# q and k copied by column blocks in DRAM and turned by transposes of 128 partitions, in a chunked attention with two MLPs

### What does this kernel compute?

```python
q_c = q.reshape(B, H, nc, chunk, D)              # k_c and v_c alike, chunk = 64
scores = scale * np.matmul(q_c, k_c.transpose(0, 1, 2, 4, 3))
scores = scores - np.max(scores, axis=-1, keepdims=True)
attn = np.exp(scores)
attn = attn / (np.sum(attn, axis=-1, keepdims=True) + 1e-09)
out = np.matmul(attn, v_c)
x = out.transpose(0, 2, 1, 3).reshape(B * S, H * D)
r = np.maximum(x @ w_in, 0.0);  x = (r * r) @ w_out              # first MLP
h = x @ w_in2                                                    # second MLP
g = np.where(h >= 1, h, np.where(h <= -1, 0.0, (h + 1) ** 2 / 4))
out = g @ w_out2
```

### Which lines change?

From group 12 on, q and k are no longer loaded from the inputs. Batches 2 to 7 of q and k are first copied within DRAM to a new tensor, in which each block of 32 columns lies by itself: eight copies for a batch, issued by SyncE between the loads of the groups 7 to 11. Group 12's load waits for all 48 copies. A load then brings each column block to the 32 partitions on which it is wanted after the turn (eight DMAs of 32 partitions in place of four of 64), and four transposes of 128 partitions turn a group. Tokens of a chunk come out by even and odd; v is loaded in that order, and the turn of the probabilities undoes it for the queries.

```diff
+SECOND_HALF = {8: ((4, 0, 2),), 9: ((4, 2, 4),), 11: ((5, 0, 2),), 12: ((5, 2, 4),)}
...
+            {0: ((2, 0, 2),), 1: ((2, 2, 4),), 3: ((3, 0, 2),), 4: ((3, 2, 4),), **SECOND_HALF})
+
+FIRST_IN_BLOCKS = 12
...
+    qk_dram = nc.dram_tensor("qk_by_block", [4, 2 * HP, B * S, BLK], F32).ap()
+    qk_rows = qk_dram.rearrange("w m (c t s) e -> c w t m (s e)", t=BLK, s=2)
...
             def load_qk(g, par):
...
+                if past(g, FIRST_IN_BLOCKS):
+                    if isinstance(g, int) and g < FIRST_IN_BLOCKS + 4:
+                        sp.wait_ge(qk_rearranged, 8 * DMA * (B - FIRST_BATCH))
+                    for j in range(2):
+                        for wid in range(4):
+                            sp.dma_start(qk_blocks[wid * BLK:(wid + 1) * BLK, par, :, j, :],
+                                         qk_rows[2 * g + j, wid]).then_inc(qk_blocks_loaded[par], DMA)
+                    return
...
+                    if past(g, FIRST_IN_BLOCKS):
+                        for s in range(2):
+                            at = j * CHUNK + s * BLK
+                            sp.dma_start(v_in[at:at + BLK, par, :].rearrange("t (h d) -> t h d", d=D),
+                                         v_blocks[c // CPB, c % CPB].rearrange("(t s) h d -> s t h d", s=2)[s]).then_inc(
+                                             v_blocks_loaded[par], DMA)
+                        continue
...
+            def rearrange_qk(b):
+
+                for a, x in ((0, q), (1, k)):
+                    blocks = x[b].rearrange("(hp r) s (w e) -> r w hp s e", r=2, e=BLK)
+                    for r in range(2):
+                        for w in range(2):
+                            sp.dma_start(qk_dram[2 * r + w, a::2, b * S:(b + 1) * S, :],
+                                         blocks[r, w]).then_inc(qk_rearranged, DMA)
...
             for g in range(6, 10):
                 load_qk(g + 1, (g + 1) % 2)
                 load_v(g, g % 2)
+                rearrange_qk(FIRST_BATCH + g - 6)
             store(1, mid[0])
             load_qk(11, 1)
             load_v(10, 0)
+            rearrange_qk(B - 2)
+            rearrange_qk(B - 1)
             load_qk(12, 0)
...
+            def turn_blocks(t, k, par, begin, end):
+
+                n = GROUPS * (t + 1) + k
+                if begin == 0:
+                    dve.wait_ge(qk_blocks_loaded[par], QK_BLOCK_DMAS * DMA * (2 * t + k // 2 - 3))
+                    dve.wait_ge(scored, n - 1)
+                for hp in range(begin, end):
+                    last = nc.vector.transpose(turned_in(par)[:, hp, :, :].rearrange("p a n -> p (a n)"),
+                                               qk_blocks[:, par, 2 * hp:2 * hp + 2, :, :].rearrange("p m j n -> p (m j n)"))
+                if end == HP:
+                    last.then_inc(qk_turned, 1)
...
+                    queries = slice(tok % 2, None, 2) if past(n, FIRST_IN_BLOCKS) else slice(tok % 2 * BLK, (tok % 2 + 1) * BLK)
```

More of the change, by code:

```diff
@@ L48 @@
               {1: (0, 0), 2: (0, 1), 3: (1, 0), 4: (1, 1), 9: (2, 0), 10: (2, 1), 11: (3, 0), 12: (3, 1)})
-SECOND_HALF = {7: ((4, 0, 6),), 8: ((4, 6, 9),), 9: ((4, 9, 12),), 10: ((4, 12, 16),), 11: ((5, 0, 4),), 12: ((5, 4, 8),),
-               13: ((5, 8, 13),), 14: ((5, 13, 16),), 15: ((6, 0, 6),)}
+SECOND_HALF = {8: ((4, 0, 2),), 9: ((4, 2, 4),), 11: ((5, 0, 2),), 12: ((5, 2, 4),)}
 QK_TURNS = ({1: ((1, 3, 8),), 2: ((1, 8, 12),), 3: ((1, 12, 16),), 4: ((2, 0, 3),), 5: ((2, 3, 8),), 6: ((2, 8, 12),),
@@ L55 @@
              5: ((3, 6, 11),), 6: ((3, 11, 16),), **SECOND_HALF},
-            {0: ((2, 6, 9),), 1: ((2, 9, 12),), 2: ((2, 12, 16),), 3: ((3, 0, 4),), 4: ((3, 4, 8),), 5: ((3, 8, 13),),
-             6: ((3, 13, 16),), **SECOND_HALF})
+            {0: ((2, 0, 2),), 1: ((2, 2, 4),), 3: ((3, 0, 2),), 4: ((3, 2, 4),), **SECOND_HALF})
+FIRST_IN_BLOCKS = 12
 PRODUCTS = ((("quarter", 0, 0), ("quarter", 0, 0), 4, True),
@@ L109, in build_program @@
     V_DMAS = 2
+    QK_BLOCK_DMAS = 2 * 4
+    V_BLOCK_DMAS = 2 * 2
     EARLY_V_DMAS = 3
@@ L115, in build_program @@
     HALF = TILE // 2
+    FIRST_BATCH = FIRST_IN_BLOCKS * GROUP // S
+    assert FIRST_BATCH + 6 == B
     assert HP == KT and 2 * D == P and DM == TILE and FT == 16 and TILES % 2 == 1
@@ L155, in build_program @@
         v_in = v_and_probs[:, 0:2, :]
+        qk_blocks = shared[:, 0:4 * TILE].rearrange("p (i m j n) -> p i m j n", i=2, m=2 * HP, j=2)
         qk_t = shared[:, 4 * TILE:6 * TILE].rearrange("p (hp a n) -> p hp a n", hp=HP, a=2)
@@ L192, in build_program @@
         last_v_loaded = sem("last_v_of_group_3_loaded")
+        qk_rearranged = sem("qk_rearranged")
+        qk_blocks_loaded = [sem(f"qk_blocks_loaded{i}") for i in range(2)]
+        v_blocks_loaded = [sem(f"v_blocks_loaded{i}") for i in range(2)]
         q_turned, k_turned, q_copied, k_copied, qk_turned, scored, headed = map(
@@ L795, in heads @@
             def heads(n, place):
-                pe.wait_ge(v_loaded[n % 2], V_DMAS * DMA * (n // 2 - 1))
+                if past(n, FIRST_IN_BLOCKS):
+                    pe.wait_ge(v_blocks_loaded[n % 2], V_BLOCK_DMAS * DMA * (n // 2 - FIRST_IN_BLOCKS // 2 + 1))
+                else:
+                    pe.wait_ge(v_loaded[n % 2], V_DMAS * DMA * (n // 2 - 1))
                 turned = probs_t(0 if n < PAIRS else n % 2)
@@ L1270, in copy_last_of_acc @@
                 nc.vector.tensor_copy(stage[:, 3, :], acc[:, 3, :]).then_inc(acc_dve, 1)
+            def turn_blocks(t, k, par, begin, end):
[8 more added lines that the diff above has]
+                    last.then_inc(qk_turned, 1)
             def turn(t, k, par, begin, end):
                 n = GROUPS * (t + 1) + k
+                if past(n, FIRST_IN_BLOCKS):
+                    turn_blocks(t, k, par, begin, end)
+                    return
                 if begin == 0:
@@ L1367, in turn_probs @@
                 for tok in (2 * part, 2 * part + 1):
+                    queries = slice(tok % 2, None, 2) if past(n, FIRST_IN_BLOCKS) else slice(tok % 2 * BLK, (tok % 2 + 1) * BLK)
                     for wid in range(2):
                         at = part * CHUNK + wid * BLK
-                        last = nc.vector.transpose(probs_t(slot)[at:at + BLK, :, tok % 2 * BLK:(tok % 2 + 1) * BLK],
+                        last = nc.vector.transpose(probs_t(slot)[at:at + BLK, :, queries],
                                                    heads[tok * BLK:(tok + 1) * BLK, :, wid * BLK:(wid + 1) * BLK])
```

### Where does the old version spend its time?

The page is one execution under the profiler, slowest core; times in us unless marked ns, Lnnn a source line. Parts: engine busy times, 40 slices in busy tenths (PEclk is TensorE's granted clock), DMA queues, the critical chain, the costliest instruction groups (busy, mean ns, idle before and its releaser), DMA issues.

```text
span 1596.6 us, 26225 instructions
## 1 busy us (share of the span) xinstructions
PE 1584.9 (99%) x9582; PEld 1323.3 (83%) x9582; DVE 1090.3 (68%) x2044; ACT 762.5 (48%) x1722; POOL 249.4 (16%) x322
## 2 busy tenths in 40 slices
PE   8999999999999999999999999999999999999999
PEld 6888888888888888888887888888888888888887
DVE  5778776667667666663146777777777777777765
ACT  5554444444344444433455454545454545555543
POOL 5644031120404010000342000000000000000000
PEclk9999999999999999999999999999999999999999
DMA  8634131231313221200435353434353433444341
GB/s 192 142 90 120 34 112 52 65 92 41 119 24 109 54 79 35 67 15 7 139 96 182 106 159 106 145 94 158 106 157 107 135 120 118 130 132 132 106 132 54
DMA packets 174508, 162.11 MB, mean 102 GB/s; under 512 B 117280, under 2 KB 123424, under 8 KB 172080
## 3 DMA queue, kind: packets, MB, share of 16 engines
q0 software_dynamic: 44448, 96.54, 20.3%
q1 hardware_dynamic: 127280, 63.26, 14.3%
q10 hardware_dynamic: 2656, 0.66, 0.2%
HBM read 133.17 MB, written 27.26 MB: 100 GB/s over the span
## 4 chain that ended last, share of the span: by engine, by line
PE 98%; DVE 1%; DMA 0%; ACT 0%; issue 0%; ACTq 0%; DVEq 0%
PE banks L704 25%; PE banks L708 25%; PE banks L634 24%; PE banks L688 14%; PE banks L691 7%; PE banks L804 1%; PE banks L816 1%; DMA shared<-in_k_dram 0%; PE banks L645 0%; DVE prob_sum L1319 0%; PE banks L792 0%; DVE score_max L1293 0%; ACT hidden_in_parts L1135 0%; DVE prob_sum_inverse L1345 0%; DVE hidden_raw L1478 0%
## 5 line engine op out<-in xcount | busy, mean ns | idle before, releaser
L708 PE MATMUL banks<-w_out_split,hidden_split 128*128 128x512 f32 x1728 | 441.8, 391 | 1.2 <-DVE hidden_split L1499 1.2
L704 PE MATMUL banks<-hidden_split,w_out_split 128*128 128x512 f32 x1728 | 418.0, 391 | 0.0
L634 PE MATMUL banks<-x_t_split,w_in_split 128*128 128x512 f32 x1716 | 409.3, 389 | 0.0
L704 PEld LDWEIGHTS banks<-hidden_split,w_out_split 128*128 128x128 f32 x1728 | 322.5, 188 | 67.7 <-issue 0.3
L634 PEld LDWEIGHTS banks<-x_t_split,w_in_split 128*128 128x128 f32 x1716 | 321.9, 188 | 66.8
L708 PEld LDWEIGHTS banks<-w_out_split,hidden_split 128*128 128x128 f32 x1728 | 303.8, 188 | 49.5 <-issue 1.3
L1062 ACT ACTIVATE banks<-banks 128x512 f32<-128x512 f32 x144 | 84.6, 587 | 376.6 <-PE banks L634 375.8
L1391 DVE TENSOR_TENSOR hidden_split<-banks,hidden_split 128x512 fp32r<-128x512 f32 x144 | 99.6, 692 | 210.6 <-ACT banks L1067 209.7
L1135 ACT COPY hidden_in_parts<-banks 128x512 f32<-128x512 f32 x288 | 169.0, 587 | 140.4 <-PE banks L691 139.0
L688 PE MATMUL banks<-x_t_split,w_in_split 128*128 128x512 f32 x720 | 225.0, 394 | 0.0
L1466 DVE TENSOR_TENSOR hidden_in_parts<-banks,hidden_in_parts 128x512 f32<-128x512 f32 x216 | 149.4, 692 | 82.8 <-ACT hidden_in_parts L1135 58.1
(11 more groups left out here) (101 smaller groups left out, 1347.7 us busy)
## 6 DMA issues: line engine op xcount, KB each, us to landing
w_in_split<-w_in_sums_split POOLq DMA_DIRECT2D x72, 1024.0 KB, 5.5
mlp_out_t<-stage SPq DMA_DIRECT2D x9, 1024.0 KB, 3.9
v_and_probs_t<-mlp_out_t SPq DMA_DIRECT2D x9, 1024.0 KB, 4.8
shared<-in_q_dram SPq DMA_DIRECT2D x68, 128.0 KB, 3.0
shared<-in_k_dram SPq DMA_DIRECT2D x68, 128.0 KB, 3.1
v_and_probs_t<-in_v_dram SPq DMA_DIRECT2D x66, 128.0 KB, 3.1
w_in_sums_split<-stage POOLq DMA_DIRECT2D x16, 512.0 KB, 3.0
out_dram<-stage SPq DMA_DIRECT2D x8, 1024.0 KB, 6.6
```

Of the source, the lines that this page charges most:

```text
L634: last = nc.tensor.matmul(h_ps[:, bank, :], w_in[:, kt, w, cols], x_t[:, par, x, kt, :], start=(kt == 0 and w == HI and x == HI), stop=(kt ...
L704: last = nc.tensor.matmul(acc[:, j, :], w_out[:, of_w, w, cols], hid[:, half, x, :], start=first, stop=end)
L708: last = nc.tensor.matmul(acc[:, j, :], hid[:, half, w, cols], w_out[:, of_w, x, :], start=first, stop=end)
```

### How fast was the old version?

| | |
|---|---|
| time, median of 3 runs | 1597.95 us (1597.56 to 1598.29) |
| the profiled execution | 1598.39 us, span 1596.6 us |
| TensorE busy | 1584.9 us (99%) |
| VectorE busy | 1090.3 us (68%) |
| ScalarE busy | 762.5 us (48%) |
| GpSimd busy | 249.4 us (16%) |
| DMA packets | 174,508, of them 117,280 under 512 bytes; 162.11 MB |
| share of TensorE in the chain that ended last | 98% |

### What was expected?

TensorE was taken to bound the kernel where the change acts, with nothing to gain; copying until 635 us, 462 us after 173, added to 1598 us gave 2060, less a little: 2050 us, range 1640 to 2200 us.

### What happened to the run time?

Change in run time: +15.7%.

The changed kernel takes 1848.42 us (median of 4 runs, 1847.77 to 1849.18), the kernel before 1598.03 us on the same chip: a ratio of 1.157, 95% interval 1.155 to 1.158. The profiled execution has a span of 1845.7 us, 249.1 us more than before's 1596.6.

The account below looks back on a forecast made before the run.

Parts of the forecast that it names:

- the four engines: DRAM copies of q and k: outermost count four on both sides, so each copy falls to four DMA engines, 27,648 pieces each.
- Nothing to gain: Wide transposes: they free 5.2 us of VectorE in each of 24 groups, none on the path, as TensorE bounds there.
- The way of the loss: Group 12's load waits for all copies, VectorE turns it first at 173 us, TensorE's next lo part behind: 462 us late.
- the price of a piece of 128 bytes: In the DRAM copies: 21.0 ns each, estimated from packets of 256 bytes and more; on four engines 581 us.
- the same sum: Copying from 54 to 635 us ends 462 us after 173; added to 1598 us, 2060 us, less a little: 2050.
- The upper end of the range: Kernel time of 2200 us, said to hold four engines on the copies at up to 27 ns a piece.
- The rival: Copies: all sixteen engines share the pieces, 145 us each, backlog ending near 205, some 35 us late, 1633 us; about 1 in 4.

### Why was the prediction right, and where its size was off?

**The cause.** The changed kernel is 250.4 us slower because each of its 48 copies within DRAM runs on four DMA engines, so that the copying takes until 416 us, while VectorE wants the first group that needs it at 173 us. The forecast, 2050 us in a range of 1640 to 2200, rested on the four engines, and the measured 1848.4 us lies inside. With the tokens as the outermost count of the copies in place of the 4 head pairs, and the same 128-byte pieces, the kernel took 1618.9 us; with each copy cut in two, of 2 head pairs each, it took 2172.7 us. A copy of 2304 pieces took 6.73 us with 4 outermost, and a half copy of 1152 pieces 6.77 us with 2: both are 576 pieces an engine, if the outermost count is the count of engines. In the Trainium skill, page "DMA: Bandwidth & Descriptors", section "Why a DMA increments its semaphore by 16 and not by 1", the engine count is the largest up to 16 that divides both outermost counts; the times with 4 and 2 outermost agree. With 576 outermost, for which that rule gives sixteen engines, a copy took 2.4 us, not a quarter of 6.73: at the pace of the four, its 125 GB/s are the work of more than eleven engines, so many engines are shown and exactly sixteen are not.

**Nothing to gain.** The forecast had TensorE as the bound and the freed VectorE time as worthless. VectorE did 130.7 us less, and from the slice in which the changed kernel first turns group 12 to the end it took 1424.2 us in place of 1423.6 us. With only the copies and the wait for them added to the kernel before, old transposes and old loads kept, it took 1852.9 us: the turning and the loading have no part in the loss.

**The way of the loss.** The forecast had group 12's load behind all copies and VectorE standing at its first turn, with TensorE behind it. That turn came at 421.5 us, where the kernel before was at 173.0 us, a delay of 248.5 us for a span longer by 249.1 us. The forecast called 173.0 us the first turn of group 12 in the kernel before. It is not: six of that group's transposes stand one slice earlier on VectorE's timeline.

```profile
163.96 2.68 DVE L1284 STREAM_TRANSPOSE shared<-shared 32x256 f32<-32x256 f32 x6
```

The changed kernel's table leaves that place out and begins at the later one, so 173.0 us was the right measure, though not for the reason given. What the forecast did not tell: most of the standing is earlier. VectorE waited 90.8 us for group 12 but 156.3 us for groups before it that are loaded as ever, since their loads queue behind copies. By the trace it made no difference for the end, as the delay is set by when the copies are done.

**The step that was off** is the price of a piece of 128 bytes, taken as 21.0 ns on each of four engines, so 581 us of copying and 462 us of delay. It measured 11.7 ns (6.73 us for 576 pieces), so 48 copies are 323 us. The 21.0 ns were the mean time for which a packet was on record in a stretch of the kernel before, where most packets had 256 bytes. The copies' own packets were on record for 18.0 ns each: 15,970 of them hold 38.2% of sixteen engines' 47 us between 353 and 400 us. But 15,970 in 47 us on four engines follow each other at 11.8 ns. So about 3.0 ns of the error came from the other kind of packets, and 6.2 ns from taking the time on record for the distance between packets. With 11.7 ns the same sum (time before, start of the copies, their length, less the 173 us) would have given 1598 + 54 + 323 - 173 = 1802 us. The copies ended about 39 us later than that sum has it (416 in place of 377 us), and 5.5 us more passed until VectorE turned the group. Other transfers ran beside them, as the queues of the changed kernel show between 60 and 110 us:

```profile
q1 hardware_dynamic: 14163, 1.81, 28.9%
q0 software_dynamic: 1200, 3.93, 27.1%
```

The copies, all that q1 held there, moved at 36 GB/s, in place of 43 where they ran alone. The upper end of the range was said to hold four engines at up to 27 ns a piece; by the forecast's own sum 27 ns give some 2220 us, and 2200 us are 26 ns.

**The rival**, to which the forecast gave 1 in 4, was that sixteen engines share the copies as they stand, 1633 us. The changed kernel took 1848.4 us, so they do not. With the tokens outermost, the kernel that comes nearest to it took 1618.9 us. There too the price was lower than 21.0 ns, 16.4 ns if there were sixteen engines, but higher than the 11.7 ns of four engines, so that the delay did not go away.

### What carries over to other kernels?

Look at the outermost count of a DMA before its bytes: the same pieces took 6.7 us with 4 outermost and 2.4 us with 576, by a permutation of the access pattern alone. A long copy in the queue that also feeds the kernel holds everything behind it, so ask for each load after it when it is wanted, not only for the one that reads the copy. And a share of DMA time divided by packets says how long a packet is on record, not how far apart packets follow: it was 18.0 ns for a distance of 11.8 ns with four engines, and 13.4 ns for 16.3 ns with the tokens outermost (165 to 184 us, counted as sixteen engines). A pace is packets over time, in a stretch where the queue is full.

### What did the runs show of the hardware that was not expected?

- Pieces of 128 bytes from DRAM to DRAM followed each other at 11.7 ns on an engine, alike with two engines at work (22 GB/s) and with four (43 GB/s), but at 16.4 ns with the tokens outermost, counted as sixteen engines, beside the kernel's other transfers. Long pieces of 24 KB made 24 GB/s an engine on four, 2.2 times the rate. The Trainium skill's page "DMA: Bandwidth & Descriptors", section "Specifications", has about 27 GiB/s an engine (29 GB/s); the 24 GB/s lie below it.
- SyncE is held while copies of 2304 short pieces drain: an issue behind others took 6.73 us (the first of all 0.78 us), and the 128 KB load behind them 6.71 in place of 0.64 us. Long pieces did not hold it so: four copies of the same bytes in pieces of 24 KB were issued in 2.6 us.
- With its stops TensorE had 11.7 us more of busy time besides the idle time: after the stop that ended at 423.0 us, at a granted clock of 0.50, twelve matmuls took 4.62 us in place of 2.88.
